# A Strassen-style expert kernel: w2's sums, w1's low parts and S4 in another order, and a semaphore per stored tile

### What does this kernel compute?

```python
def _attn_ref(q, k, v, g_norm):          # q, k, v: 4 x 8 x 576 x 64
    kv = np.einsum('bhsd,bhse->bhde', k, v)
    out = np.einsum('bhsd,bhde->bhse', q, kv)
    rms = np.sqrt(np.mean(out * out, axis=-1, keepdims=True) + 1e-06)
    return (out / rms * g_norm).astype(np.float32)

def _moe_ref(x, w_in, w_out, alpha):     # w_in: 512 x 2048
    h = x @ w_in
    g = np.maximum(h, 0.0) + alpha * np.minimum(h, 0.0)
    return (g @ w_out).astype(np.float32)

def _moe2_ref(x, w_gate, w1, w2):        # w1: 8 x 512 x 1024, w2: 8 x 1024 x 512
    P = np.exp(x @ w_gate - (x @ w_gate).max())
    for _ in range(8):
        P /= P.sum(1, keepdims=True) + 1e-09
        P /= P.sum(0, keepdims=True) + 1e-09
        P *= N / E
    out = np.zeros((N, D), dtype=np.float32)
    for e in range(E):
        h = np.maximum(x @ w1[e], 0.0)
        out += P[:, e:e + 1] * (h @ w2[e])
    return out.astype(np.float32)
```

### Which lines change?

The w2 sums of the first pair go ahead of the gates' steps and of the M5 snapshot on VectorE and ScalarE (and in unit 56 ahead of C22's low part); the low parts of w1 there wait for the unit two before and no longer for M7 of the one before; GpSimd's weight_sums_low has one more wait (rest_lo). In the later pairs S4's sum follows C11's gating on VectorE, and its high and low parts follow those of M7's difference. The gates are turned one unit later. The stores of the first pair have a semaphore per tile, and the first two tiles are stored ahead of the last sums. In the last unit M3 has banks of its own.

```diff
--- before.py
+++ after.py
@@ -236,7 +236,7 @@
         cols_taken = sem("cols_taken")
         gate_step = sem("gate_step")
         gated = sem("gated")
-        out_done = sem("out_done")
+        tile_out = [sem(f"tile_out{t}") for t in range(TILES)]
         gT_done = sem("gT_done")
         gT_taken = sem("gT_taken")
         gt_out = sem("gt_out")
@@ -372,9 +372,6 @@
                 at += found[-1][1]
             return found
 
-        def stores_before(p, t):
-            return sum(len(pieces(i // TILES, i % TILES)) for i in range(TILES * p + t))
-
 
 
 
@@ -422,7 +419,7 @@
         GATE_UNIT = MLP_UNITS + 2
         COLUMNS_AT = {(GATE_UNIT + 1 + (r + 1) // 2, 6 if r % 2 == 0 else 2): r for r in range(ROUNDS)}
         GATED_UNIT = GATE_UNIT + 1 + ROUNDS // 2
-        GT_UNIT = GATED_UNIT + 1
+        GT_UNIT = GATED_UNIT + 2
 
         def rolling(d):
             return ps[:, d, 0:BLK]
@@ -430,7 +427,9 @@
         def persistent(m, d):
             return ps[:, (2 if m == M2 else 4) + d, 0:BLK]
 
-        def y_bank(m, d):
+        def y_bank(u, m, d):
+            if m == M3 and u == UNITS - 1:
+                return ps[:, 6 + d, 0:BLK]
             return persistent(m, d) if m in (M2, M5) else rolling(d)
 
         def both_rolling():
@@ -586,14 +585,13 @@
                     sp.dma_start(rows, ot[o:o + n, OUT_ORDER.index(j) % 2, c:c + DH2])\
                         .then_inc(block_out[OUT_ORDER.index(j) % 2], 16)
 
-            def store(p):
-                for t in range(TILES):
-                    sp.wait_ge(y_taken, TILES * (sums_before(MLP_UNITS + EXPERTS * CHUNKS * (p + 1)) - 1) + t + 1)
-                    for at, n in pieces(p, t):
-                        b, tg, r = at // SEQ, at % SEQ // ROWS, at % ROWS
-                        rows = out.rearrange("(b p t) d -> b t p d", b=BATCH, t=TG)[b, tg, r:r + n, :]
-                        o = at - (TILES * p + t) * P
-                        sp.dma_start(rows, acc[o:o + n, t, :]).then_inc(out_done, 16)
+            def store_tile(t):
+                sp.wait_ge(y_taken, TILES * (sums_before(FIRST_S) - 1) + t + 1)
+                for at, n in pieces(0, t):
+                    b, tg, r = at // SEQ, at % SEQ // ROWS, at % ROWS
+                    rows = out.rearrange("(b p t) d -> b t p d", b=BATCH, t=TG)[b, tg, r:r + n, :]
+                    o = at - t * P
+                    sp.dma_start(rows, acc[o:o + n, t, :]).then_inc(tile_out[t], 16)
 
             for u in range(UNITS + 1):
                 if u < FIRST_S:
@@ -618,8 +616,11 @@
                     for f in range(4):
                         load_factor(u, f)
                     store_factors(u - 1)
+                    store_tile(0)
+                    store_tile(1)
                     store_sums(u - 1)
-                    store(0)
+                    for t in range(2, TILES):
+                        store_tile(t)
                     for f in range(4, PRODUCTS):
                         load_factor(u, f)
                 else:
@@ -638,7 +639,8 @@
                             if u - 1 - late >= FIRST_S and last_chunk(chunk(u - 1 - late)) and f == at:
                                 store_block(stage_of(u - 1 - late), j)
             store_block(STAGES - 1, C12)
-            sp.wait_ge(out_done, 16 * stores_before(1, 0))
+            for t in range(TILES):
+                sp.wait_ge(tile_out[t], 16 * len(pieces(0, t)))
             for i in range(2):
                 sp.wait_ge(block_out[i], 16 * blocks_out(STAGES - 1, OUT_ORDER[2 + i]))
 
@@ -684,7 +686,7 @@
 
                 r = raw1[:, u % 2].rearrange("p k c -> p (k c)")
                 pool.wait_ge(b_hi, u + 1)
-                if u >= FIRST_S:
+                if u >= FIRST_S or caches(u - 2):
                     pool.wait_ge(m_done, PRODUCTS * (u - 1))
                 elif u >= 1:
                     pool.wait_ge(m_done, PRODUCTS * (u - 1) + M7 + 1)
@@ -709,6 +711,7 @@
             def weight_sums_low(u):
 
                 pool.wait_ge(t2_hi, u - MLP_UNITS + 1)
+                pool.wait_ge(rest_lo, 2 * u + 2)
                 nc.gpsimd.tensor_tensor(raw2_parts[:, u % 2].rearrange("p i d -> p (i d)"),
                                         raw2[:, u % 2].rearrange("p i d -> p (i d)"), t2h[:, :].bitcast(F32),
                                         ALU.subtract).then_inc(t2_lo, 1)
@@ -767,12 +770,13 @@
                 if u > FIRST_S:
                     sum_low(u - 1, M5, s1r[:, :], 1)
                     sum_low(u - 1, M6, s2r[:, :], 2)
-                    sum_low(u - 1, M3, graws[:, AT2[M3], 1, :], 3)
-                    sum_low(u - 1, M7, graws[:, AT2[M7], 1, :], 4)
+                    sum_low(u - 1, M7, graws[:, AT2[M7], 1, :], 3)
                 if u == FIRST_S:
                     weight_sums_low(u - 1)
                 if u < UNITS:
                     gated_low(u, M1, g11r[:, :], 0)
+                if u > FIRST_S:
+                    sum_low(u - 1, M3, graws[:, AT2[M3], 1, :], 4)
                 if u + 1 < UNITS:
                     first_low(u + 1)
                 if u < UNITS:
@@ -984,8 +988,7 @@
                 if uses:
                     sum_high(w, M5, s1r[:, :], 1)
                     sum_high(w, M6, s2r[:, :], 2)
-                    sum_high(w, M3, graws[:, AT2[M3], 1, :], 3)
-                    sum_high(w, M7, graws[:, AT2[M7], 1, :], 4)
+                    sum_high(w, M7, graws[:, AT2[M7], 1, :], 3)
                 if v >= 2 and last_chunk(v - 2):
                     take_out(stage_of(u - 2), C12)
                 if makes:
@@ -995,6 +998,9 @@
                         rest_high(w, C22)
                         weight_sums_high(w)
                     gated_high(u, M1, g11r[:, :], 1)
+                if uses:
+                    sum_high(w, M3, graws[:, AT2[M3], 1, :], 4)
+                if makes:
                     if u + 1 < UNITS:
                         first_high(u + 1)
                     if len(splits) > 0:
@@ -1047,6 +1053,8 @@
                     if mlp(u - 1):
                         rest_high(u - 1, C21)
                     rest_high(u - 1, C22)
+                if caches(u - 1):
+                    weight_sums_high(u - 1)
                 if 1 <= u < FIRST_S - 1:
                     sums_high(u + 1)
                 if u == 1:
@@ -1056,8 +1064,6 @@
                     factor_high(s, splits[1])
                 sc.wait_ge(m_done, PRODUCTS * u + M5 + 1)
                 nc.scalar.activation(m5s[:, :], side_bank(u), ACT.Copy).then_inc(snap, 1)
-                if caches(u - 1):
-                    weight_sums_high(u - 1)
                 take_x2(u, 3)
                 if u >= 1:
                     second_high(u)
@@ -1192,12 +1198,8 @@
                     nc.vector.tensor_copy(acc[:, t, :], ps[:, t, :]).then_inc(y_taken, 1)
                     return
                 share = gate[:, TILES * p + t, e:e + 1]
-                if e == 0:
-                    dve.wait_ge(out_done, 16 * stores_before(p, 0))
-                    nc.vector.tensor_scalar(acc[:, t, :], ps[:, t, :], share, None, ALU.mult).then_inc(y_taken, 1)
-                else:
-                    nc.vector.scalar_tensor_tensor(acc[:, t, :], ps[:, t, :], share, acc[:, t, :], ALU.mult, ALU.add)\
-                        .then_inc(y_taken, 1)
+                nc.vector.scalar_tensor_tensor(acc[:, t, :], ps[:, t, :], share, acc[:, t, :], ALU.mult, ALU.add)\
+                    .then_inc(y_taken, 1)
 
             steps = [0]
 
@@ -1270,6 +1272,8 @@
                     else:
                         dve.wait_ge(c_done, sums_made(u, n + 1))
                     if j == C11 and v >= 1:
+                        dve.wait_ge(ssum, 4 * (v - 1) + 3)
+                    if j == C12 and v >= 1:
                         dve.wait_ge(ssum, 4 * v)
                     if j != C22:
                         if v >= 1:
@@ -1281,7 +1285,6 @@
             def gated_sums(u):
 
                 v = chunk(u)
-                s4 = graws[:, AT2[M3], 1, :]
                 dve.wait_ge(gg, 4 * v + 4)
                 if v == 0:
                     dve.wait_ge(t2_out, 32 * STAGE_UNITS)
@@ -1292,18 +1295,24 @@
                 if v >= 1:
                     dve.wait_ge(s_lo, 4 * (v - 1) + 2)
                 nc.vector.tensor_tensor(s2r[:, :], s1r[:, :], g11r[:, :], ALU.subtract).then_inc(ssum, 1)
+
+            def gated_last_sum(u):
+
+                v = chunk(u)
                 dve.wait_ge(ssum, 4 * v + 2)
                 if v >= 1:
                     dve.wait_ge(b_done, 2 * PRODUCTS * v)
                 else:
                     dve.wait_ge(y_done, TILES * FIRST_S)
-                nc.vector.tensor_tensor(s4, g12r[:, :], s2r[:, :], ALU.subtract).then_inc(ssum, 1)
+                nc.vector.tensor_tensor(graws[:, AT2[M3], 1, :], g12r[:, :], s2r[:, :], ALU.subtract).then_inc(ssum, 1)
 
             def gated_difference(u):
 
                 v = chunk(u)
                 if v >= 1:
```

(22 more changed lines are left out.)

### What did one profiled run look like?

How to read it: one execution, slowest core, us unless ns; L and a number is a source line. 1 busy time by engine, 2 the same in 40 slices (tenths; PEclk the granted TensorE clock), 3 DMA queues, 4 the chain that set the end, 5 groups by cost and what they waited for, 6 DMA issues and landing times.

```text
span 1972.6 us, 30569 instructions
## 1 busy us (share of the span) xinstructions
PE 1928.8 (98%) x10836; PEld 1798.2 (91%) x10836; DVE 1273.4 (65%) x2122; ACT 816.2 (41%) x1500; POOL 1274.3 (65%) x964
## 2 busy tenths in 40 slices
PE   8999999999999999999999999999999999999997
PEld 7889888898878888888889999999999999999996
DVE  4655556554565433444457777889877777777775
ACT  5644444444443444444433333333433333333332
POOL 2766566565667777777646766766675676676673
PEclk9999999999999999999999999999999999999998
DMA  9422222123666777777787777777777777777773
GB/s 246 119 75 65 65 65 72 58 72 117 234 225 222 259 241 250 245 245 240 259 270 223 225 238 223 237 230 214 219 238 244 223 228 227 229 232 240 221 234 99
DMA packets 306903, 388.01 MB, mean 197 GB/s; under 512 B 21152, under 2 KB 209728, under 8 KB 306752
## 3 DMA queue, kind: packets, MB, share of 16 engines
q1 hardware_dynamic: 306032, 386.03, 62.1%
q10 hardware_dynamic: 720, 0.03, 0.0%
HBM read 288.91 MB, written 97.07 MB: 196 GB/s over the span
## 4 chain that ended last, share of the span: by engine, by line
PE 92%; DVE 3%; POOL 1%; DMA 1%; issue 1%; ACT 1%; SPq 1%; DVEq 0%; ACTq 0%
PE ps L1628 14%; PE ps L1630 14%; PE ps L1631 14%; PE ps L1692 8%; PE ps L1694 8%; PE ps L1693 8%; PE ps L1658 7%; PE ps L1660 7%; PE ps L1659 7%; DMA qkv<-in_v 1%; PE ps L1522 1%; PE ps L1505 1%; POOL w1l L697 0%; POOL w2p L704 0%; DVE hh L1159 0%
## 5 line engine op out<-in xcount | busy, mean ns | idle before, releaser
L1628 PE MATMUL ps<-ring_parts,w1h 128*128 128x384 f32 x1552 | 529.2, 341 | 3.1 <-DVE hh L1158 2.8
L1631 PE MATMUL ps<-ring_parts,w1l 128*128 128x384 f32 x1552 | 521.2, 336 | 0.0
L1330 DVE TENSOR_TENSOR eacc<-ps,eacc 128x384 f32<-128x384 f32 x500 | 312.3, 651 | 163.9 <-PE ps L1694 163.9
L691 POOL TENSOR_TENSOR w1l<-raw,w1h 128x768 fp32r<-128x768 f32 x120 | 225.6, 1880 | 158.3 <-PE ps L1631 157.5
L1630 PE MATMUL ps<-x_parts,w1h 128*128 128x384 f32 x960 | 322.2, 336 | 0.0
L1628 PEld LDWEIGHTS ps<-ring_parts,w1h 128*128 128x128 f32 x1552 | 292.3, 188 | 28.5 <-DVE g11r L1279 9.6
L1692 PE MATMUL ps<-gparts,w2f 128*128 128x384 f32 x896 | 306.0, 342 | 7.8 <-DVE eacc L1328 4.1
L1694 PE MATMUL ps<-gparts,w2f 128*128 128x384 f32 x896 | 301.2, 336 | 0.0
L1693 PE MATMUL ps<-gparts,w2f 128*128 128x384 f32 x896 | 301.2, 336 | 0.0
L1631 PEld LDWEIGHTS ps<-ring_parts,w1l 128*128 128x128 f32 x1552 | 292.2, 188 | 0.0
L1658 PE MATMUL ps<-w2p,hh 128*128 128x512 f32 x672 | 266.0, 396 | 4.5 <-POOL w2p L704 4.5
(11 more groups left out here) (159 smaller groups left out, 3596.0 us busy)
## 6 DMA issues: line engine op xcount, KB each, us to landing
w2f<-w2c SPq DMA_DIRECT2D x448, 256.0 KB, 4.6
raw<-in_moe_w SPq DMA_DIRECT2D x192, 256.0 KB, 3.9
w1h<-w1c SPq DMA_DIRECT2D x64, 512.0 KB, 5.8
w1l<-w1c SPq DMA_DIRECT2D x64, 512.0 KB, 7.5
w2c<-w2p SPq DMA_DIRECT2D x96, 256.0 KB, 5.4
w1c<-w1h SPq DMA_DIRECT2D x32, 512.0 KB, 5.3
w1c<-w1l SPq DMA_DIRECT2D x32, 512.0 KB, 6.2
w2c<-t2h SPq DMA_DIRECT2D x32, 512.0 KB, 2.9
```

What stands on the lines that cost most here:

```text
L691: nc.gpsimd.tensor_tensor(w1l[:, u % 2, B22:T1, :].rearrange("p m c -> p (m c)"), r[:, KW:4 * KW], w1h[:, u % 2, B22:T1, :].rearrange("p m ...
L1330: nc.vector.tensor_tensor(dst, src, dst, ALU.add).then_inc(e_taken, 1)
L1628: nc.tensor.matmul(bank, wh, xh, start=(i in (M1, M5) or i == M2 and u <= FIRST_S) and kt == 0, stop=False, skip_group_check=True)
L1631: last = nc.tensor.matmul(bank, wl, xh, start=False, stop=kt == KH - 1, skip_group_check=True)
```

### What were the times without the change?

| | before |
|---|---|
| time, median of 3 (range) | 1974.39 us (1972.51 to 1976.5) |
| profiled execution: time / span | 1974.38 / 1972.6 us |
| TensorE matmul busy | 1928.8 us, 98% |
| weight load busy | 1798.2 us, 91% |
| VectorE / ScalarE / GpSimd busy | 65% / 41% / 65% |
| share of the chain of waits that ended last | TensorE 92%, VectorE 3%, GpSimd 1%, DMA 1% |
| mean granted TensorE clock | 0.994 |
| DMA | 388 MB, mean 197 GB/s |

### Did it help?

Run time went down by 1.5%.

| | before | after |
|---|---|---|
| time, median (range), 4 runs each | 1974.7 us (1972.51 to 1976.5) | 1945.02 us (1941.53 to 1947.76) |
| ratio, 95% interval | | 0.9849 (0.983 to 0.9868) |
| profiled execution: time / span | 1974.38 / 1972.6 us | 1947.76 / 1946.0 us |
| mean granted TensorE clock | 0.994 | 0.997 |

The account below looks back on a forecast made before the run. TensorE, busy 98% of the span, was taken to bound the kernel, so only its waits could be won. Terms 11 - 1 + 6 + 4 + 2 = 22 us off gave 1952 us, range 1942 to 1966.

Parts of the forecast that it names:

- w2's low parts come too late for TensorE: First pair, expert units: weight loads wait 11.9 us in 26 waits for GpSimd; t2h about 2 us sooner; 11 us off.
- The sums now stand before the gates' small steps: First pair: w2's sums, moved ahead of the gates' small VectorE steps, may give back 1 us.
- S4 behind the gating: Second pair onwards: third product's weights wait 9.6 us in 59 waits for C11's gating; S4's sum goes behind; 6 us off.
- The turn between the pairs: Between first and second pair: TensorE's 4.13 us stand for the eviction stays in part; 4 us off, half of it clock.
- The last unit and the gates' transposes: Last unit and the transposes of the gates: together perhaps 2 us off.
- The strongest way to be slower: GpSimd and VectorE's sums run together, slower; half splits 0.3 us late in 96 units; about +7 us, 1981 us; chance 0.05.

### Why was the prediction right in direction and range, and low in size?

It forecast 1952 us, 22 us less; measured were 1945.0 us, 29.7 us less. **The main cause of the outcome** is the earlier place of w2's sums in the first pair: moved forward alone, with nothing else changed, they made the kernel 16.5 us faster (1974.9 to 1958.4 us). The second is S4's sum, an operand of the second layer, put behind C11's gating on VectorE: alone 11.3 us (1974.9 to 1963.5 us). Together that is 27.8 of 29.7 us. The two do not quite add: in each profile 1.6 or 1.7 us of the difference lie behind the start of the last unit, where neither edit does anything and where only the profile of the kernel before is long (40.0 us, all others 38.3 to 38.7).

- *w2's low parts come too late for TensorE; t2h, the high part of w2's sums, 2 us sooner cures it; I take 11 us off.* Right in mechanism and nearly in size: GpSimd was 0.80 us late in the unit shown and is 0.95 us early now, and the cached units fell from 15.88 us (up to 16.4 in a few) to 15.64 us, which is 6.8 us, with 3.7 us more in the four units with the gates' rounds. That the freed wait for M7 was needed too is wrong: with the sums moved and that wait kept, the cached units were as short, and with only that wait changed they were not shorter at all.
- *The sums now stand before the gates' small steps, which may give back 1 us.* Wrong. Those four units gained 0.9 us each, from waits that the 11 us already counted (4.2 of the 11.9 us stood in them), and nothing came back.
- *S4 behind the gating; the 59 waits are partly hidden by the running matmul; I take 6 us off.* This is the term that was sized too low: it is worth 8.5 to 8.7 us. The later pairs became 8.7 us shorter in the trace of the changed kernel and 8.5 with S4's sum moved alone. The waits were hidden very little: units went from 14.77 to 14.64 us, 0.13 of the 0.16 us that each wait had shown. What the prediction didn't see at all are six units with the next stage's splits, 15.3 us long: there VectorE was 90% busy and TensorE's loads waited 0.8 us a unit, most of it likely for VectorE. With S4's sum at 0.62 in place of 1.25 us and the split at 0.96 in place of 2.53 us they fell to 14.64 us and the waits were gone. Some 1.4 us came back where the second pair of blocks meets the third: TensorE, now ahead, stands 1.5 us there for a load of w2 that landed 9.2 us after its issue, where half of these loads land within 4.6 us; six output stores had been issued behind it.
- *The turn between the pairs; the stand stays in part, behind the second sum's low part; 4 us, half of it clock.* The stand fell from 4.13 to 2.87 us and is ended by just that low part (s1r to the end of that part took 3.6 us before and 3.5 us now), and the unit became 3.84 us shorter in the trace, 1.3 of it stand and the rest a clock that held (the granted clock was 0.50 and then 0.68 in the eight microseconds after the stand before, and 1.00 now). But that the size fits is luck: a kernel that differs only in when the gates are turned runs the same program here and took 21.06 us, nearly as long as before (21.55). And the credit went to the wrong edit. With the sums moved alone the turn gained 2.4 us; with the stores and their one semaphore put back into the changed kernel the whole took 1946.2 us (one run), no clear loss against 1945.0. The two stores put ahead delay the last sums' store by 3 us, so they gave a new wait for the old one. With a semaphore per tile and the stores left behind, the turn took 15.0 us in its profile, against 17.7; the timed runs (1944.4 and 1945.0 us) don't tell those two apart.
- *The last unit and the gates' transposes, 2 us.* Too low for the gates, nothing for the last unit. The unit where the gates end fell from 20.79 to 15.98 us: 2.9 us with the sums moved alone, 1.3 us net by turning the gates a unit later, and 0.35 us that no run isolates. From the start of the last unit to the end it is 38.3 to 38.7 us in four kernels with the new banks and 38.3 to 38.4 us in three with the old ones, the 40.0 us of the kernel before aside.
- *The strongest way to be slower: GpSimd and VectorE now run together and slow each other.* It did not come. They do take turns, but the new orders put them in each other's way less: VectorE's busy time fell from 1273.4 to 1227.9 us with the same number of instructions, 37 us of it S4's sums. GpSimd's rose by 10 us, from 1274.3 to 1284.4.

Some 2 us of the timed gain are not placed: in the two traces the stretches that the change touches became 27.8 us shorter (that the two timed gains above also add up to 27.8 is chance), and single runs differ by several microseconds in the first units and at the turn.

### What carries over to other kernels?

Where TensorE is 98% busy, read the waits of its weight loads: a 0.16 us wait that came once a unit in 59 units cost 0.13 us in each ordinary one. Follow a late operand back to the first engine in its chain that could have begun sooner, and move that; the semaphore in the middle that looks like the gate (here M7's) may bind nothing. When a store is put ahead in a shared queue, look for what it now stands in front of.

### What did the runs show of the hardware?

- VectorE and GpSimd took turns on subtractions that read two SBUF operands each, and a small lead decided who waited: the same VectorE split took 2.53 us when it began 0.12 us behind GpSimd and 0.96 us when it began 0.06 us ahead, the same GpSimd subtraction 1.85 or 2.60 us.
- A stand of TensorE of nearly the same length may or may not cost the clock. After 2.87 us in the changed kernel, the first matmul took 0.41 and the next 0.34 us, and the granted clock was 1.00 in the windows after it; after 2.80 us with the sums moved alone they took 0.52 us and the clock averaged 0.57 (between 1.2 and 2.4 GHz) for four microseconds; after 3.47 us with the gates' turn put back it was 0.50, which is 1.2 GHz. The turn took 17.71, 19.17 and 21.06 us in these three, and one profile of it proves little.
- Times of the same program vary in places far from the edit. With only M7's wait changed one run came out 4.9 us lower, while the stretches in which the edit acts were the same to 0.03 us. The second unit of the MLP, which no edit touches, took 17.5 to 17.8 us in three traces and 16.2 us in five.
